# Attention and two dense layers on one core: q and k transposed raw as one tile, and batch 0's weight product in halves in a bank of its own

### What does this kernel compute?

```python
# q, k, v: (4, 8, 576, 64) f32; tau = 0.02; x: (2304, 512) after attention
scores = scale * np.matmul(q, k.transpose(0, 1, 3, 2))            # scale = 1/8
thresh = np.max(scores, axis=-1, keepdims=True) - tau
scores = np.where(scores >= thresh, scores, -1000000000.0)
scores = scores - np.max(scores, axis=-1, keepdims=True)
attn = np.exp(scores)
attn = attn / (np.sum(attn, axis=-1, keepdims=True) + 1e-09)
x = np.matmul(attn, v)                        # then heads side by side: (2304, 512)
a = x @ w1; b = x @ w2                        # 512 -> 1024
x = (a * b @ w3) @ w_out                      # 1024 -> 1024 -> 512
h = x @ w_in                                  # 512 -> 2048
return (h * (1.0 / (1.0 + np.exp(-h))) @ w_out2)   # 2048 -> 512
```

### What does the change do?

q and k of a head are loaded side by side into one tile of 128 columns and transposed as they are, four times 128 rows ("qk") and once 64 rows ("qkr"), in slot 0 of a head. ScalarE copies the result to `qk_lo` (q's half scaled), then its high part into `q_st`; GpSimd takes the low part; five DMA copies of 64 partitions put the parts where `k_st` and `q_st` want them (two for k's high part, two for k's low part, one for q's low part, the last of them after the first two have landed). For head 0 the engines make these copies. In window 0 a w34 job is mostly cut into two halves of 12 matmuls in two slots, at the end of the slot, in bank 1, which it shares only with half of the v products; all other jobs there use bank 0. x's low part of batch 0's first halves moves from GpSimd to VectorE.

```diff
-    w34_todo = [("w3t", 0, 0), ("w3t", 0, 1)]
+    W3T_AT, W34_AT = {}, {}
     for n in range(KF):
...
+        W3T_AT[5 * n + 2], W3T_AT[5 * n + 3] = ("w3t", n, 0), ("w3t", n, 1)
+    for n in range(2 * KF):
+        job = ("w34", n // 2, n % 2)
+        at_slot = 5 * (n // 2) + (3 if n % 2 == 0 else 5)
+        if n in (0, 2 * KF - 3, 2 * KF - 2, 2 * KF - 1):
+            W34_AT[{0: 4, 2 * KF - 3: 35, 2 * KF - 2: 38, 2 * KF - 1: 39}[n]] = (job, 0, KF)
+        else:
+            W34_AT[at_slot], W34_AT[at_slot + 1] = (job, 0, KF // 2), (job, KF // 2, KF)
...
     def plan_window(b):
             if s == -FIRST:
-                plan[s] += [("q", 0), ("k", 0), ("qk", 0)]
+                plan[s] += [("qk", 0), ("qkr", 0)]
             if t == 0 and (b < B - 1 or h + 1 < H):
-                plan[s] += [("q", h + 1)]
-            if t == 1 and s > 0 and (b < B - 1 or h + 1 < H):
-                plan[s] += [("k", h + 1), ("qk", h + 1)]
+                plan[s] += [("qk", h + 1), ("qkr", h + 1)]
...
+            order.append((job, n % 2 if s < 0 else int(job[0] == "pv" and job[2] == 1)))   # window 0's banks
+            if w34_ends(s):
+                order.append((W34_AT[s][0], 1))
...
-    def sp_swap_k(sp, b, h):
+    def sp_place_hi(sp, b, h):
 
         odd = h % 2
-        sp_until(sp, *read(b, *head_jobs(h)))
-        sp.dma_start(k_st[0:D, odd, 1, :].bitcast(F32), k_st[D:P, odd, 0, :].bitcast(F32)).then_inc(k_swapped[odd], 16)
-        sp.dma_start(k_st[D:P, odd, 1, :].bitcast(F32), k_st[0:D, odd, 0, :].bitcast(F32)).then_inc(k_swapped[odd], 16)
+        sp_until(sp, (qk_hi_made, b * H + h + 1))
+        for to in (k_st[0:D, odd, 0, :], k_st[D:P, odd, 1, :]):
+            sp.dma_start(to.bitcast(F32), q_st[D:P, odd, 0:S].bitcast(F32)).then_inc(k_hi_placed, 16)
+
+    def sp_place_lo(sp, b, h):
+
+        odd = h % 2
+        sp_until(sp, (qk_lo_made, b * H + h + 1))
+        for to in (k_st[0:D, odd, 1, :], k_st[D:P, odd, 0, :]):
+            sp.dma_start(to.bitcast(F32), qk_lo[D:P, :].bitcast(F32)).then_inc(qk_placed[odd], 16)
+        sp_until(sp, (k_hi_placed, 32 * (b * H + h + 1)))
+        sp.dma_start(q_st[D:P, odd, 0:S].bitcast(F32), qk_lo[0:D, :].bitcast(F32)).then_inc(qk_placed[odd], 16)
...
-        if kind in ("q", "k"):
-
-            pe.wait_ge(qk_hi_made, 2 * (b * H + i) + 1 + (kind == "k"))
-            pe.wait_ge(qk_lo_made, 2 * (b * H + i) + 1 + (kind == "k"))
+        if kind == "qk":
+
+            for n in range(2):
+                pe.wait_ge(qk_landed[n], 32 * (b * H + i + 1))
             for t in range(FULL):
-                last = nc.tensor.transpose(acc[:, t * P:(t + 1) * P], qk_nat[:, "qk".index(kind), t, :].bitcast(F32), ident[:, :])
-        elif kind == "qk":
-
-            for n in range(2):
-                last = nc.tensor.transpose(acc[:, n * P:(n + 1) * P], qk_nat[:, n, FULL, :].bitcast(F32), ident[:, :])
+                last = nc.tensor.transpose(acc[:, t * P:(t + 1) * P], qk_nat[:, t, :], ident[:, :])
+        elif kind == "qkr":
+
+            last = nc.tensor.transpose(acc[:, 0:REM], qk_nat[0:REM, FULL, :], ident[0:REM, 0:REM])
...
+    def pe_first_window(pe):
+        for s, jobs in slots(0).items():
+            ahead = 1 if s % NT == 3 else 0
+            for job in jobs[:ahead]:
+                pe_job(pe, 0, job)
+            if tile_there(0, s - 2):
+                pe_transpose(pe, 0, s - 2)
+            early = len(jobs) if s < 0 else max(ahead, 1)
+            for job in jobs[ahead:early]:
+                pe_job(pe, 0, job)
+            if tile_there(0, s + 2):
+                pe_scores(pe, 0, s + 2)
+            for job in jobs[early:]:
+                pe_job(pe, 0, job)
+            if s in W34_AT:
+                pe_w34(pe, *W34_AT[s])
...
-    def act_split_qk(act, g, n):
-
-        act.wait_ge(qk_landed[n], 32 * (g + 1))
-        nc.scalar.copy(qk_nat[:, n, :, 0:D], qk_raw[:, n, :, D:2 * D]).then_inc(qk_hi_made, 1)
+    def act_qk_hi(act, b, h):
+
+        g, odd = b * H + h, h % 2
+        since(act, scores_ready, (g - 1) * NT)
+        wait_all(act, read(b, *head_jobs(h)))
+        nc.scalar.copy(q_st[:, odd, 0:S], qk_raw).then_inc(qk_hi_made, 1)
...
+        if kind in ("qk", "qkr"):
+            g = b * H + i
+            since(act, qk_placed[(i + 1) % 2], 48 * ((g + 1) // 2))
+            to = slice(0, FULL * P) if kind == "qk" else slice(FULL * P, S)
+            nc.scalar.mul(qk_raw[:, to], acc[:, 0:to.stop - to.start], qk_scale[:, :]).then_inc(bank_free[bank], 1)
...
-    def pool_split_qk(pool, g, n):
-        pool.wait_ge(qk_hi_made, 2 * g + n + 1)
-        nc.gpsimd.tensor_tensor(qk_nat[:, n, :, D:2 * D], qk_raw[:, n, :, D:2 * D], qk_nat[:, n, :, 0:D].bitcast(F32),
-                                ALU.subtract).then_inc(qk_lo_made, 1)
+    def pool_qk_lo(pool, b, h):
+        pool.wait_ge(qk_hi_made, b * H + h + 1)
+        nc.gpsimd.tensor_tensor(qk_lo[:, :], qk_raw, q_st[:, h % 2, 0:S].bitcast(F32), ALU.subtract).then_inc(qk_lo_made, 1)
...
+    def x_lo_on_dve(piece):
+
+        batch, _, e = piece
+        return batch == 0 and e == 0
```

More of the change, by code:

```diff
@@ L61, in build_kernel @@
     LAST = SLOTS + FIRST - 1
-    W34_FIRST = 2
-    W34_AT = {}
-    w34_todo = [("w3t", 0, 0), ("w3t", 0, 1)]
+    W3T_AT, W34_AT = {}, {}
     for n in range(KF):
[L67 to L72, removed]
+        W3T_AT[5 * n + 2], W3T_AT[5 * n + 3] = ("w3t", n, 0), ("w3t", n, 1)
[6 more added lines that the diff above has]
+            W34_AT[at_slot], W34_AT[at_slot + 1] = (job, 0, KF // 2), (job, KF // 2, KF)
     W2_REST = max(W34_AT) + 1
+    assert NT == 5 and KF == 8 and W2_REST == SLOTS
     SCALE = 1.0 / 8.0
@@ L167, in build_kernel @@
     thr_add, _ = place("thr_add", [P, 1], F32)
+    qk_scale, _ = place("qk_scale", [P, 1], F32)
     den_add, _ = place("den_add", [P, 1], F32)
@@ L178, in build_kernel @@
     v_raw, _ = place("v_raw", [P, NT, D], F32)
-    qk_nat, _ = place("qk_nat", [P, 2, NT, 2 * D], F32R)
-    qk_raw = qk_nat[:, :, :, :].bitcast(F32)
+    qk_nat, _ = place("qk_nat", [P, NT, 2 * D], F32)
+    qk_lo, _ = place("qk_lo", [P, S], F32R)
+    qk_raw = qk_lo[:, :].bitcast(F32)
     p_rem, _ = place("p_rem", [P, NT, 2 * REM], F32R)
@@ L202, in build_kernel @@
     wo_landed, w3_landed = [sem(f"wo_landed{n}") for n in range(4)], sem("w3_landed")
-    k_swapped = [sem("k_swapped0"), sem("k_swapped1")]
+    scale_made, act_begun = sem("scale_made"), sem("act_begun")
+    k_hi_placed, qk_placed = sem("k_hi_placed"), [sem("qk_placed0"), sem("qk_placed1")]
     u_stored = [sem("u_stored0"), sem("u_stored1")]
@@ L261, in plan_window @@
                 plan[s].append(todo.pop(0))
-            if b == 0 and s in W34_AT:
-                plan[s].append(W34_AT[s])
-            if t == 1 and len(plan[s]) > 2:
+            if b == 0 and s in W3T_AT:
+                plan[s].append(W3T_AT[s])
+            if t == 0 and len(plan[s]) > 2:
                 plan[s][1], plan[s][2] = plan[s][2], plan[s][1]
@@ L273, in build_kernel, with w34_ends, bank_order @@
     TAIL = B
[L274 to L282, removed]
+    plans = {b: plan_window(b) for b in range(B)}
+    def w34_ends(s):
+        return W34_AT.get(s, (None, 0, 0))[2] == KF
+    def bank_order():
+        order = []
+        for s, jobs in plans[0].items():
+            for n, job in enumerate(jobs):
+                order.append((job, n % 2 if s < 0 else int(job[0] == "pv" and job[2] == 1)))
+            if w34_ends(s):
+                order.append((W34_AT[s][0], 1))
+        yield 0, order
+        for b in range(1, B):
+            yield b, [(job, n % 2) for n, job in enumerate(job for jobs in plans[b].values() for job in jobs)]
+        yield TAIL, [(job, n % 2) for n, job in enumerate(dense_jobs())]
+    turns, used = {}, [0, 0]
+    for b_of, jobs_of in bank_order():
+        for job_of, bank_of in jobs_of:
+            used[bank_of] += 1
+            turns[b_of, job_of] = (bank_of, used[bank_of])
     def fixed(b):
@@ L287, in key_of @@
     def key_of(b):
[L288 to L294, removed]
+        return b
     def job_turn(b, job):
-        return turn(b, place_of[key_of(b)][job])
+        return turns[b, job]
     def wait_job(eng, b, job):
@@ L335, in head_jobs @@
     def head_jobs(h):
-        return [(kind, h) for kind in ("q", "k", "qk")]
+        return [(kind, h) for kind in ("qk", "qkr")]
     def slots(b):
@@ L414, in sp_until @@
     def sp_until(sp, *waits):
-        wait_aside(sp, (cleared, 2), *waits)
+        wait_aside(sp, (cleared, 1), *waits)
     def sp_load_qk(sp, g):
@@ L420, in sp_load_qk @@
             head = one_head(src, g)
-            sp.dma_start(qk_raw[:, n, 0:FULL, D:2 * D],
+            cols = slice(n * D, (n + 1) * D)
+            sp.dma_start(qk_nat[:, 0:FULL, cols],
                          head[0:FULL * P].rearrange("(t p) d -> p t d", p=P)).then_inc(qk_landed[n], 16)
-            sp.dma_start(qk_raw[0:REM, n, FULL, D:2 * D], head[FULL * P:S]).then_inc(qk_landed[n], 16)
```

(101 more changed lines are left out.)

3 lines of the change are left out of this document (2 added, 1 removed).

### Where does the old version spend its time?

One profiled execution on the slowest core, in us unless ns is written; L12 is line 12 of the kernel. 1 busy time (PEld: TensorE's weight loads), 2 busy tenths in 40 slices (PEclk: granted clock), 3 DMA queues, 4 the chain that ended last, 5 costly groups with the idle time before them and its releaser, 6 DMA issues.

```text
span 1084.9 us, 20902 instructions
## 1 busy us (share of the span) xinstructions
PE 1038.9 (96%) x6960; PEld 982.1 (91%) x6960; DVE 737.1 (68%) x1709; ACT 599.9 (55%) x1213; POOL 596.8 (55%) x829
## 2 busy tenths in 40 slices
PE   5889889999999999999999999999999999899998
PEld 4888788999999999999999899989988999789997
DVE  6767777777767777777777442556778676786662
ACT  6566666766666666566666433444356344554442
POOL 6566666756657656667665432344446444454442
PEclk9899999999999999999999999999999999999999
DMA  6324231221222131212221021242214421231201
GB/s 188 91 69 120 90 74 41 50 52 46 46 56 52 35 74 29 63 46 49 54 52 29 23 78 42 75 144 76 78 40 136 136 74 44 78 121 54 79 21 58
DMA packets 112008, 74.98 MB, mean 69 GB/s; under 512 B 64544, under 2 KB 96288, under 8 KB 111904
## 3 DMA queue, kind: packets, MB, share of 16 engines
q1 hardware_dynamic: 111904, 73.66, 24.4%
HBM read 55.05 MB, written 9.44 MB: 59 GB/s over the span
## 4 chain that ended last, share of the span: by engine, by line
PE 86%; DVE 5%; issue 3%; ACT 2%; POOL 1%; DMA 1%; SPq 1%; ACTq 0%; DVEq 0%; POOLq 0%
PE acc_ps L666 18%; PE tr_ps L736 16%; PE sc_ps L763 12%; PE acc_ps L678 9%; PE acc_ps L648 6%; PE sc_ps L595 6%; PE acc_ps L763 5%; PE tr_ps L609 5%; PE acc_ps L698 4%; PE acc_ps L624 3%; DVE prob L1073 1%; DVE neg_max L1059 1%; PE acc_ps L633 1%; PE acc_ps L650 1%; DVE w3t_lo L1120 1%
## 5 line engine op out<-in xcount | busy, mean ns | idle before, releaser
L1320 POOL TENSOR_SCALAR prob<-prob,row_inv,p_add 128x576 f32<-128x576 f32 (+1 forms) x160 | 133.7, 836 | 130.3 <-DVE row_inv L1088 130.3
L1385 POOL TENSOR_TENSOR g_lo<-gate,g_hi 128x384 fp32r<-128x384 f32 x96 | 104.8, 1102 | 147.2 <-ACT g_hi L969 147.2
L666 PE MATMUL acc_ps<-x_hi,w_hi 128*128 128x288 f32 x512 | 156.1, 305 | 3.6 <-POOL x_lo L1366 3.6
L666 PE MATMUL acc_ps<-x_lo,w_hi 128*128 128x288 f32 x512 | 150.8, 294 | 0.0
L666 PE MATMUL acc_ps<-x_hi,w_lo 128*128 128x288 f32 x512 | 150.7, 294 | 0.0
L1073 DVE SCALAR_TENSOR_TENSOR prob<-sc_ps,thresh,prob 128x576 f32<-128x576 f32 (+1 forms) x160 | 129.4, 809 | 19.7 <-ACT prob L811 19.7
L1059 DVE TENSOR_REDUCE neg_max<-sc_ps 128x1 f32<-128x576 f32 (+1 forms) x160 | 120.0, 750 | 21.8 <-PE sc_ps L595 21.8
L811 ACT ACTIVATE prob<-sc_ps,neg_max 128x576 f32<-128x576 f32 (+1 forms) x160 | 119.1, 745 | 12.4 <-DVE neg_max L1059 10.7
L823 ACT CAST pt_hi<-tr_ps 128x512 fp32r<-128x512 f32 (+1 forms) x160 | 87.4, 546 | 69.1 <-PE tr_ps L609 68.0
L595 PE MATMUL sc_ps<-k_st,q_st 128*128 128x288 f32 x640 | 120.1, 311 | 4.8 <-DVE prob L1073 3.2
L736 PE MATMUL tr_ps<-uo_hi,wq_hi 128*128 128x384 f32 x336 | 113.1, 337 | 7.3 <-DVE part_sb L1210 6.0
(11 more groups left out here) (133 smaller groups left out, 2908.8 us busy)
## 6 DMA issues: line engine op xcount, KB each, us to landing
w_f<-in_moe_w_in_dram SPq DMA_DIRECT2D x48, 256.0 KB, 4.4
wo_f<-in_moe_w_out_dram SPq DMA_DIRECT2D x24, 512.0 KB, 3.7
k_st<-k_st SPq DMA_DIRECT2D x62, 144.0 KB, 2.5
u_dram<-u_sb SPq DMA_DIRECT2D x32, 144.0 KB, 1.7
out_dram<-o_sb SPq DMA_DIRECT2D x18, 256.0 KB, 2.2
qk_nat<-in_q_dram SPq DMA_DIRECT2D x32, 128.0 KB, 2.1
qk_nat<-in_k_dram SPq DMA_DIRECT2D x32, 128.0 KB, 2.4
v_raw<-in_v_dram SPq DMA_DIRECT2D x32, 128.0 KB, 2.2
```

Of the source, the lines that this page charges most:

```text
L666: last = nc.tensor.matmul(acc[:, 0:HALF], w[:, kt, m * P:(m + 1) * P], x[:, kt, cols], start=(kt == 0 and w is hi and x is x_hi), stop=(kt ...
L1320: nc.gpsimd.tensor_scalar(p, p, row_inv[0:m, s % 2:s % 2 + 1], p_add[0:m, :], ALU.mult, ALU.add).then_inc(normed, 1)
L1385: nc.gpsimd.tensor_tensor(g_lo[g % 2][:, quarter, :], gate[:, quarter, :], g_hi[g % 2][:, quarter, :].bitcast(F32), ALU.subtract).then_inc ...
```

### How fast was the old version?

| | before |
|---|---|
| time, median of 3 runs | 1088.61 us (1086.76 to 1089.08) |
| time of the profiled execution | 1086.66 us |
| its span | 1084.9 us |
| PE busy | 1038.9 us (96%), 6960 instructions |
| DVE busy | 737.1 us (68%), 1709 |
| ACT busy | 599.9 us (55%), 1213 |
| POOL busy | 596.8 us (55%), 829 |
| DMA | 74.98 MB, mean 69 GB/s |

### What did the forecast say?

TensorE was taken to bound the kernel where the change acts. From 1088.6 us, less 16.5 for transposes, plus 1.5 given back, less 8 for batch 0's waits, came 1065.6; predicted 1,065 us, range 1,055 to 1,077.

### What happened to the run time?

The kernel now needs 0.79% more time.

The changed kernel takes 1095.91 us (median, 1093.21 to 1097.31) against 1086.76 us (1085.69 to 1089.08) for the kernel before: a ratio of 1.0079, 95% interval 1.0065 to 1.0094. It is 9.1 us slower by the medians, 8.6 us by the ratio. The forecast was 1,065 us.

What follows compares the result with a forecast made beforehand.

Steps and rivals of the forecast that it cites:

- the two terms of the sum: Fewer q and k transposes, 16.5 us less with 1.5 us given back, and batch 0's waits, about 8 us less.
- Ten transposes a head become five, 0.52 us less, 16.5 us in all, 1.5 us given back.: TensorE, 32 heads: five transposes fewer at 0.10 us each, the last on 64 rows; 16.5 us saved, 1.5 us given back.
- light slots would lean on VectorE: Transposes leave mostly the slot that becomes lightest, where VectorE needs about 2.5 us a slot; 1.5 us given back.
- Halved w34 jobs in a bank of their own recover about 8 us of batch 0's waits.: Batch 0: halved w34 jobs, spread between tiles, recover about 8 us of TensorE's waits; the crowded other bank keeps the rest.
- The five copies fit, not by much.: Each head's copy chain ends some 8 us after the hi copy, against about 10 us until the scores need it.
- the way to the other side: Last copy lands 1.5 us late for each of 31 heads: 46 us given back, near 1,110 us; slower overall 0.05.

### Why was the prediction wrong?

The main cause of the slowdown: of the 9.1 us that the change costs (8.6 by the ratio), 5 us are an effect of memory addresses in the last layer and have nothing to do with the work that was changed. The change adds a tile of 32 bytes ahead of the attention tiles, and the operands of the last layer that share their memory move by 32 bytes. The kernel before with an unused tile of 32 bytes, and no other edit, was 5.1 us slower by the ratio (1.0047, 1.0029 to 1.0066), and a pair of the last layer (the layer is 24 such pieces of work) took 15.71 us for 15.50. The changed kernel with its tile placed where it moves nothing fell from ratio 1.0079 to 1.0028, 5.5 us, and its pairs took 15.50 us. 24 pairs at 0.21 us are 5.0 us. The prediction had no term for the last layer at all; it took code that the diff doesn't touch for time that it doesn't touch. The Trainium skill, SBUF — State Buffer, section "Operand start alignment", says that an operand need only start at a multiple of its element size, and that the runs behind this rule timed nothing. The traces agree that such addresses work; they add that they don't all cost the same.

The main cause of the miss is another. The sum promised 23 us less and the kernel took 9 us more, 32 us apart. The addresses are 5 of these. The rest are the two terms of the sum, each wrong by 12 to 13 us: the transposes brought 2 to 3 us of their 15, and the new order in batch 0 cost 4.6 us where 8 were to come back.

- "Ten transposes a head become five, 0.52 us less, 16.5 us in all, 1.5 us given back." With the new q and k path alone (old order in batch 0), the stretch from head 8 to head 31 (heads counted from 0, 23 of them in windows 1 to 3) took 424.7 us against 424.2; 12 us less was expected of them. Two things ate it. First, the fifth transpose works on 64 rows between neighbours of 128 rows, and it was priced like the others, at 0.1 us. It holds TensorE for 0.30 us, where two transposes of 128 rows held it for 0.14 us. With one of 128 rows and zeros below in its place, the stretch fell to 420.9 us, and single heads (12, 20, 28) took 18.0 us against 18.5, the 0.5 us of the prediction. The Trainium skill, TensorEngine Tiling (Array Packing), says under "Tiling Modes", "Key Properties", that a change of tiling mode drains the TensorE; the 0.30 us agrees with that, though no run here separates the drain from the change of shape as such. Second, the transposes taken out were filler. In the heads whose slot 1 has no dense job, the v product now comes before VectorE has made the last tile's low part and starts about 0.4 us late (ten heads, 3.8 us in the kernel with 128 rows), and such heads gained nothing. That light slots would lean on VectorE was seen, and priced at 1.5 us for the whole run.
- "Halved w34 jobs in a bank of their own recover about 8 us of batch 0's waits." They cost 4.6 us instead (with the new order alone, ratio 1.0044, 1.0028 to 1.0060). The waits that were to go, 12.2 us in pieces of at most 0.9 us, came back as 14.7 us in eight waits, seven of them 1.98 us: with w34 in one bank all else shares the other, and the second w3t job comes right behind the first. TensorE's idle time in a head fell from 2.5 to 2.3 us only. And long waits cost twice. After one of 1.98 us the granted clock was 0.57 over 4 us, matmuls of 256 columns started 0.21 us apart and not 0.12, and a head with such a fall took 20.1 us where one without took 18.7. Before the change a head took 19.2 us, so the new order is a gain while the clock holds and a loss where it falls. The largest single loss is head 6, 16.0 us before and 20.6 us with the new order, which puts eight w3t transposes, one of the long waits and a fall of the clock there, where the kernel before had none of them. The kernel before had w3t and w34 jobs in turn, their banks alternating.
- The obvious fix fails. Giving the second w3t job the other bank was expected to return 8 to 14 us and cost 15 us more: TensorE waited for the same VectorE elsewhere, 10.8 us before scores and 9.1 us before w34 jobs, and the mean clock of the stretch from 20 to 200 us was 0.91. What in batch 0's order would keep both the halves and the clock wasn't found.
- "The five copies fit, not by much." Right in the main. They land 2.3 to 2.6 us after issue (medians), the low part takes GpSimd 1.43 us (1.6 us were assumed), and the last copy lands 7.4 us after the high part is made (median; 8 were assumed). But it can come later, up to 9.8 us, and in six of 31 heads the scores start 0.09 us after the landing; TensorE idles 1.8 us there in all. So the way to the other side that the prediction named, late copies in every head worth 46 us, is there at a small fraction of its price. The kernel got slower on the two terms that looked safe and on one that wasn't there.

The parts nearly add up. The q and k path alone cost 2.7 us, the 5 us of its 32 bytes included, so it is a gain of 2 to 3 us without them; the new order alone cost 4.6 us. Together that is 7.3 us, against 9.1 us measured (7.6 and 8.6 by the ratios). Most of the difference is in windows 1 to 3, which take 426.1 to 426.4 us in the three kernels with both parts and 424.2 to 424.7 us with either alone. Of these, 0.8 to 1.1 us is one head, 22, in all three: one copy of k's high part took SyncE 1.7 to 1.8 us to issue there and 0.6 us in the q and k path alone, the last copy was issued some 1 us later, and the scores of head 24 waited for it (0.73 us in the changed kernel). In the changed kernel's trace another 0.9 us, in head 30, is a fall of the clock at 622 us. Why that issue is slow is open.

### What carries over to other kernels?

Before a change to one stage is judged, time the stages that it doesn't touch: a new small tile moves all that is placed behind it, and 32 bytes were worth 0.5% here. Place such tiles at the end, and compare like with like. Take a bundle apart before it is dropped: the new q and k path with its remainder as 128 rows, and the old order in batch 0, ran in 1081.88 us, ratio 0.9956 (0.9941 to 0.9971), though its pairs took 15.6 us for their addresses. Price a TensorE instruction by the shape of its neighbours as well as by its columns, and ask of every instruction that is removed what waited unseen behind it. A few long waits of TensorE were worse here than many short ones of the same sum: the clock fell after three to five of the seven waits of 2.0 us in a trace, and in the kernel before after none of its waits of 0.9 us.

### What did the runs show of the hardware that was not expected?

- Matmuls of 384 and 512 columns ran 1 to 2% slower in all kernels where the operands of the last layer lay 32 bytes further on (15.71 us a pair in four kernels, 15.50 or 15.51 in the three without a move), and 0.7% slower at 64 bytes (15.61 to 15.63 in one). Counted from the kernel's first tile, whose own address isn't on record, the first moved operand starts 64 bytes past a multiple of 128 in the kernel before, 96 past one with 32 bytes more, and on one with 64 bytes more. The matmuls of 512 columns slowed too (0.226 to 0.229 us before, 0.229 to 0.233 us after), though their own operands didn't move. The windows of attention, whose tiles also move, didn't slow: 424.3 against 424.2 us. The mechanism is open; only which address goes with which time is shown.
- A single transpose of 64 rows between matmuls of 128 rows took 0.30 us of TensorE's time, one of 128 rows in its place about 0.3 us less to the next transposes (0.73 us against 1.03 us).
- Half clock doesn't show in busy time: TensorE's busy share was 100% in a stretch of 4 us at a granted clock of 0.57, with 23 matmuls in it, and 36 in the stretch behind it at 1.00.
